# Fewer and wider transfers of each head quad, ahead of the weight pieces: a change to a fused mLSTM and expert kernel

### What is the reference?

```python
for t in range(S):                                   # mLSTM, for every batch and head
    m_new = maximum(f_gate[t] + m, i_gate[t])
    f_stab, i_stab = exp(f_gate[t] + m - m_new), exp(i_gate[t] - m_new)
    m = m_new
    C = f_stab * C + i_stab * outer(v[t], k[t])
    n = f_stab * n + i_stab * k[t]
    y[t] = sigmoid(o_gate[t]) * (C @ q[t]) / maximum(abs(n @ q[t]), 1)
x = y as [3072 tokens, 320]
x = ((x @ w1) * (x @ w2)) @ w3 @ w_out               # 320 -> 1024 -> 1024 -> 320
out = maximum(maximum(x @ u1, x @ u2), x @ u3) @ u_out   # 320 -> 768 -> 320
```

### What does the change do?

What it does, part by part:

- Keys and queries (head size on the partitions) lie side by side in one array and come in one transfer (qk_s, rows of 4096 bytes). Token keys and output gates come in another (kg_s, 1280 bytes a row; in the last chunk the gates alone), with a semaphore of their own (kg_in). Values are laid out in memory with 42 columns a head and come as 672 contiguous bytes a row; the two columns of ones are written by GpSimd afterwards (set_ones, a multiply of ones by ones), and attend waits for that (ones_ok) in place of val_in.
- load_decay and the rows of keys and queries no longer wait for kw_ok and gate_ok; only the kg transfer does. tanh and weigh_keys wait for kg_in.
- In the prologue SP issues pieces 0 and 1 in turn k = 2, after w3(3), decay 4 and (piece 1) the store of the later decays; piece k - 1 in turn k; pieces 7 and 8 only in the first body, after quad (1, 1).
- ScalarE: weights of k + 1 before its gate, product_hi(0) at the end of turn 3 in place of the start of turn 4, piece_hi(k - 2) for k from 2. VectorE: piece_lo(k - 3) for k from 3, and the last one after the loop, before the last normaliser.
- GpSimd: for k from 1 the mask of k + 1 before the keys of k; then the ones of k.
- TensorE: steps (4,0) and (4,1) take tiles 0 and 1 of both first, then tiles 2 and 3.

```diff
             def load_rows(c, k, rows):
-                slot, sm = k % 2, quad_in[k % 2]
-                sp.dma_start(k_s[0:rows, slot, :], kT[c, k, 0:rows, :]).then_inc(sm, 16)
-                sp.dma_start(q_s[0:rows, slot, :], qT[c, k, 0:rows, :]).then_inc(sm, 16)
-                if not final(c):
-                    sp.dma_start(kn_s[:, slot, :], kn[c, k]).then_inc(sm, 16)
-                sp.dma_start(og_s[:, slot, :], og[c, k]).then_inc(sm, 16)
+                slot = k % 2
+                sp.dma_start(qk_s[0:rows, slot].rearrange("r a n -> r (a n)"), qkT[c, k, 0:rows, :]).then_inc(quad_in[slot], 16)
             def first_quad(k):
                 wait(sp, s["scored"], k - 1)
-                wait(sp, s["kw_ok"], k - 1)
-                wait(sp, s["gate_ok"], k - 1)
                 load_rows(0, k, DIM)
+                load_keys(0, k)
             def load_quad(c, k):
                 n = quad(c, k)
                 wait(sp, s["weighted"], n - 1)
+                load_decay(c, k)
+                load_rows(c, k, ST)
+                load_keys(c, k)
+
+            def load_keys(c, k):
+                n, slot = quad(c, k), k % 2
+                w0 = HQ * DIM if final(c) else 0
                 if not final(c):
                     wait(sp, s["kw_ok"], n - 1)
                 wait(sp, s["gate_ok"], n - 1)
-                load_decay(c, k)
-                load_rows(c, k, ST)
+                sp.dma_start(kg_s[:, slot, w0:KGW], kg[c, k, :, w0:KGW]).then_inc(kg_in[slot], 16)
             def load_values(c, k):
                 n, slot = quad(c, k), k % 2
                 wait(sp, s["attended"], n - 1)
-                sp.dma_start(vn_s[:, slot, :, 0:DIM], vn[c, k].rearrange("t (h d) -> t h d", d=DIM)).then_inc(val_in[slot], 16)
+                sp.dma_start(vn_s[:, slot].rearrange("p h d -> p (h d)"), vn[c, k]).then_inc(val_in[slot], 16)
...
             load_decay(0, 2)
-            load_piece(0)
             load_decay(0, 3)
-            load_piece(1)
             for k in range(2, QUADS):
...
                 if k == 2:
+                    load_piece(0)
                     sp.wait_ge(s["rest_ok"], 4 + REST)
...
-                if k < N_AB:
-                    load_piece(k)
-            for n in range(N_AB, N_AB + NSTAGE):
-                load_piece(n)
+                load_piece(k - 1)
...
+                    if isinstance(c, int) and c == 0 and k == 1:
+                        for n in range(QUADS - 1, N_AB + NSTAGE):
+                            load_piece(n)
...
+            def set_ones(c, k):
+                pool.wait_ge(val_in[k % 2], once_loaded(c, k))
+                pool.tensor_tensor(vn_s[:, k % 2, :, DIM:DN], one_s[:], one_s[:], ALU.mult).then_inc(s["ones_ok"], 1)
...
             for k in range(QUADS):
+                if k >= 1 and k + 1 < QUADS:
+                    mask(0, k + 1)
                 weigh_keys(0, k)
-                if k + 1 < QUADS:
-                    mask(0, k + 1)
+                set_ones(0, k)
+                if k == 0:
+                    mask(0, 1)
...
-                pe.wait_ge(val_in[slot], 16 * (c * (QUADS // 2) + k // 2 + 1))
+                pe.wait_ge(s["ones_ok"], n + 1)
...
-            steps_after = [[(0, 1), (1, 0)], [(1, 1), (2, 0)], [(2, 1), (3, 0)], [(3, 1)], [(4, 0), (4, 1)],
+            steps_after = [[(0, 1), (1, 0)], [(1, 1), (2, 0)], [(2, 1), (3, 0)], [(3, 1)],
+                           [(4, 0, range(2)), (4, 1, range(2)), (4, 0, range(2, 4)), (4, 1, range(2, 4))],
                            [(5, 0), (5, 1)], [(6, 0)], [(6, 1)]]
...
             for k in range(QUADS):
-                if k == 4:
-                    product_hi(0)
                 if k >= 1:
                     first_out(k - 1)
                 if k == 2:
                     rest_of_gates()
                 if k + 1 < QUADS:
+                    first_weights(k + 1)
                     first_gate(k + 1)
-                    first_weights(k + 1)
-                if 1 <= k <= N_AB:
-                    piece_hi(k - 1)
+                if k == 3:
+                    product_hi(0)
+                if k >= 2:
+                    piece_hi(k - 2)
...
                 if k >= 1:
                     weigh(0, k)
-                    if 2 <= k <= N_AB + 1:
-                        piece_lo(k - 2)
+                    if k >= 3:
+                        piece_lo(k - 3)
                     normaliser(0, k - 1)
                     gate_out(0, k - 1)
+            piece_lo(N_AB - 1)
             normaliser(0, QUADS - 1)
```

More of the change, by code:

```diff
@@ L56 @@
 STAGE_W = FF1
-LOADS = 5
+KGW = 2 * HQ * DIM
 MASKED = -1.0e30
@@ L69, in wait, with build @@
         eng.wait_ge(sem, count)
-def build(nc, qT, kT, kn, vn, og, ig, fg, wab, w3T, wout1, wmax, wout2, out):
+def build(nc, qkT, kg, vn, ig, fg, wab, w3T, wout1, wmax, wout2, out):
     with ExitStack() as ctx:
@@ L248, in quad_loaded, with once_loaded @@
             if isinstance(c, int) and c == 0:
[L249 to L252, removed]
+                return 16 * (k // 2 + 1)
+            return 16 * (2 * (c * (QUADS // 2) + k // 2 + 1) - QUADS // 2)
+        def once_loaded(c, k):
+            return 16 * (c * (QUADS // 2) + k // 2 + 1)
         def decay(c, k):
@@ L431, in _ @@
         def _(pool):
-            pool.memset(k_s[0:Z_ROWS], 0.0).then_inc(s["zero_ok"], 1)
-            pool.memset(q_s[0:Z_ROWS], 0.0).then_inc(s["zero_ok"], 1)
+            pool.memset(qk_s[0:Z_ROWS], 0.0).then_inc(s["zero_ok"], 1)
             pool.memset(ident[:], 1.0).then_inc(s["ident_ok"], 1)
@@ L442, in _ @@
                                pattern=[[1, L]], channel_multiplier=-1).then_inc(s["causal_ok"], 1)
-            pool.memset(vn_s[:], 1.0).then_inc(s["ones_ok"], 1)
+            pool.memset(one_s[:], 1.0).then_inc(s["one_ok"], 1)
             pool.memset(row_sel[:], 1.0).then_inc(s["row_sel_ok"], 1)
@@ L474, in mask @@
                 pool.tensor_tensor(d4, d4, causal[:].unsqueeze(1).broadcast_to([P, HQ, L]), ALU.add).then_inc(s["masked"], 1)
+            def set_ones(c, k):
+                pool.wait_ge(val_in[k % 2], once_loaded(c, k))
+                pool.tensor_tensor(vn_s[:, k % 2, :, DIM:DN], one_s[:], one_s[:], ALU.mult).then_inc(s["ones_ok"], 1)
             def weigh_keys(c, k):
                 n, slot = quad(c, k), k % 2
-                if isinstance(c, int) and c == 0:
-                    pool.wait_ge(quad_in[slot], quad_loaded(c, k))
+                pool.wait_ge(kg_in[slot], once_loaded(c, k))
                 wait(pool, s["attended"], n - 1)
@@ L652, in product_step @@
                               w1o_raw[:, k, :], k == 0, k == AB_TILES - 1)
-                if j == W3_TILES - 1:
+                if j == W3_TILES - 1 and 3 in tiles:
                     last.then_inc(s["wk_done"], 1)
@@ L676, in _ @@
                 for step in steps_after[k]:
-                    if step == (4, 0):
+                    if step == (4, 0, range(2)):
                         pe.wait_ge(s["gcol_rest"], 3)
@@ L1187, in dims, with spaced @@
         return np.concatenate([x.reshape(CHUNKS, QUADS, DIM, HQ * L)] * PARTS, axis=2)
+    def spaced(x):
+        return np.pad(x.reshape(CHUNKS, QUADS, L, HQ, DIM), ((0, 0),) * 4 + ((0, DN - DIM),)).reshape(CHUNKS, QUADS, L, HQ * DN)
     a = inputs
     laid = {
-        "qT": dims(a["q"]), "kT": dims(a["k"]), "kn": steps(a["k"]), "vn": steps(a["v"]), "og": steps(a["o_gate"]),
+        "qkT": np.concatenate([dims(a["k"]), dims(a["q"])], axis=3),
+        "kg": np.concatenate([steps(a["k"]), steps(a["o_gate"])], axis=3), "vn": spaced(steps(a["v"])),
         "ig": a["i_gate"].reshape(BH, SEQ), "fg": a["f_gate"].reshape(BH, SEQ),
```

23 lines of the change are left out of this document (14 added, 9 removed).

### Where does the old version spend its time?

How to read it: one execution, slowest core, us unless ns; L and a number is a source line. 1 busy time by engine, 2 the same in 40 slices (tenths; PEclk the granted TensorE clock), 3 DMA queues, 4 the chain that set the end, 5 groups by cost and what they waited for, 6 DMA issues and landing times.

```text
span 692.2 us, 10650 instructions
## 1 busy us (share of the span) xinstructions
PE 681.4 (98%) x3456; PEld 563.6 (81%) x3456; DVE 395.8 (57%) x855; ACT 284.6 (41%) x600; POOL 90.8 (13%) x108
## 2 busy tenths in 40 slices
PE   8999999999999999999999999999999999999997
PEld 6777888888888888888888888888888888887785
DVE  7367888754667743676743576753566743322422
ACT  2355766332645422654432555422555422322211
POOL 4231232020123100021200031100011000000000
PEclk9999999999999999999999999999999999999999
DMA  8987576060454410354410245410154100100001
GB/s 251 312 245 190 151 212 191 20 162 1 128 138 122 116 39 0 103 138 139 120 37 0 89 123 138 140 38 0 53 142 117 48 1 1 38 1 0 1 1 38
DMA packets 69070, 65.51 MB, mean 95 GB/s; under 512 B 30076, under 2 KB 46780, under 8 KB 69036
## 3 DMA queue, kind: packets, MB, share of 16 engines
q1 hardware_dynamic: 68668, 64.64, 33.5%
q10 hardware_dynamic: 368, 0.44, 0.2%
HBM read 57.80 MB, written 4.03 MB: 89 GB/s over the span
## 4 chain that ended last, share of the span: by engine, by line
PE 92%; DVE 2%; DMA 2%; ACT 1%; SPq 1%; issue 0%; DVEq 0%; ACTq 0%
PE ring L503 54%; PE acc L503 24%; PE ybank L503 10%; PE sbank L503 3%; DMA og_s<-in_og 2%; PE tbank L594 1%; PE tbank L503 1%; DMA g_f<-in_fg 0%; DVE x1T L1142 0%; DVE gm L1024 0%; DVE hid L1043 0%; DVE sc_s L947 0%; ACT gm L732 0%; ACT decay L748 0%; DVE ab_rem L932 0%
## 5 line engine op out<-in xcount | busy, mean ns | idle before, releaser
L503 PE MATMUL ring<-x1T,mx_hi 128*128 128x512 f32 x432 | 152.8, 394 | 0.3 <-ACT left L732 0.2
L503 PE MATMUL ring<-xT,ab_hi 128*128 128x512 f32 x384 | 136.8, 397 | 0.0
L732 ACT ACTIVATE gm<-hid 128x512 fp32r<-128x512 f32 x84 | 53.1, 632 | 168.3 <-DVE hid L1043 130.0
L474 POOL TENSOR_TENSOR decay_s<-decay_s,causal 128x512 f32<-128x512 f32 x41 | 53.9, 1314 | 421.1 <-DMA og_s<-in_og 415.0
L503 PE MATMUL acc<-gm,wp 128*128 128x512 f32 x384 | 97.8, 396 | 0.6 <-DVE gm L1024 0.4
L503 PEld LDWEIGHTS ring<-x1T,mx_hi 128*128 128x128 f32 x432 | 81.2, 188 | 18.3 <-ACT left L732 0.7
L732 ACT ACTIVATE left<-ring 128x512 f32<-128x512 f32 x84 | 49.9, 593 | 92.4 <-PE ring L503 92.4
L503 PEld LDWEIGHTS acc<-gm,wp 128*128 128x128 f32 x384 | 71.6, 188 | 17.8 <-ACT gm L732 0.8
L1024 DVE TENSOR_TENSOR gm<-hid,gm 128x512 fp32r<-128x512 f32 x84 | 59.1, 703 | 46.5 <-ACT gm L732 46.5
L503 PEld LDWEIGHTS ring<-xT,ab_hi 128*128 128x128 f32 x384 | 72.3, 188 | 15.0 <-DVE hid L1031 0.3
L503 PE MATMUL ring<-x1T,mx_lo 128*128 128x512 f32 x216 | 84.2, 390 | 0.0
(11 more groups left out here) (150 smaller groups left out, 886.7 us busy)
## 6 DMA issues: line engine op xcount, KB each, us to landing
decay_s<-phi_d SPq DMA_DIRECT2D x41, 256.0 KB, 4.0
k_s<-in_kT SPq DMA_DIRECT2D x40, 240.0 KB
q_s<-in_qT SPq DMA_DIRECT2D x40, 240.0 KB
og_s<-in_og SPq DMA_DIRECT2D x48, 80.0 KB
vn_s<-in_vn SPq DMA_DIRECT2D x48, 80.0 KB, 2.4
w_raw<-in_w3T SPq DMA_DIRECT2D x7, 512.0 KB, 5.8
kn_s<-in_kn SPq DMA_DIRECT2D x40, 80.0 KB
out_y<-stage SPq DMA_DIRECT2D x12, 256.0 KB, 2.1
```

What stands on the lines that cost most here:

```text
L474: pool.tensor_tensor(d4, d4, causal[:].unsqueeze(1).broadcast_to([P, HQ, L]), ALU.add).then_inc(s["masked"], 1)
L503: return pe.matmul(o, l, r, start=start, stop=stop)
L732: return act.activation(o, i, ACT.Copy)
```

### How long did it take before?

| | us |
|---|---|
| median of 3 runs | 694.55 (694.39 to 694.87) |
| the profiled execution | 694.11 |
| its span in the profile | 692.2 |
| TensorE busy | 681.4 (98%) |
| VectorE, ScalarE, GpSimd busy | 395.8, 284.6, 90.8 |
| prologue, to the first matmul on xT | 64.46 |

### What was predicted before the run?

TensorE was taken as the bound, busy 681.4 of 692.2 us. Gains 0.66 + 0.51 + 1.16 + 0.8 = 3.13 off 694.11 gave 690.98, with 0.44 added 691.4; own range 690.6 to 692.2, with rivals 690.7 to 694.0.

### Did it help?

The edit saved 0.55% of the run time.

The changed kernel takes 690.31 us (median of 16 runs, 689.02 to 695.02) against 694.78 for the kernel before beside it (16 runs, 693.03 to 696.74): ratio 0.9945, interval 0.9928 to 0.9962. On the 694.55 of the forecast that is 690.7, against the 691.4 forecast. Faster, near the forecast, and, as the rest shows, partly for reasons that the prediction did not have.

The account below looks back on a forecast made before the run.

Parts of the forecast that it names:

- Part 1: Prologue transfers: with pieces moved back, TensorE's waits for w1o (0.66 us) and quad 3's rows (0.51) both go.
- next late at both places: nothing on the load side: Prologue, after the first two waits go: no load is next late there, only TensorE's own order.
- Part 6: Start of chunk 0: earlier quad loads cut first xT matmul to first block1_out from 9.26 to 8.45; gain 0.8 us.
- Part 2: Prologue, step (4,0): earlier gate, earlier product_hi(0) and reordered tiles remove the 1.16 us wait for tbank, margin 3 us.
- Part 3: Prologue, ScalarE and VectorE: splitting pieces one turn later costs nothing; the last piece_lo, 1.22 us, fits in slack of 2.74.
- Part 4: SP's waits: piece 5 ahead of quad 7's rows could delay its scores; taken as zero, with 0 to 2 us kept.
- rival A: SP loop before quad 7: a new wait of 1 to 2 us for late rows, 692.4 to 693.4; 20%.
- Rival B: Prologue: full queue, so w3(3), w1o(3) or quad 4's gate land as now; 0.5 to 1.5 won, 693.0 to 694.0; 12%.
- Part 5: GpSimd: 48 new multiplies writing ones, 0 to 0.45 us each, 0.1 taken; attend not delayed, nothing won or lost.
- C: VectorE, held by GpSimd, empties banks or starts chunk 0 late; half of 1.16 and 0.8 left, 692.4; 8%.
- D: GpSimd's order: keys and ones behind the next mask, late decays hold five attends, 7.0 us in all, 698.4; 10%.
- Chunk periods unchanged: Loops: chunk periods stay at 106.6 us; a change would break the argument that the loop is closed to this change.

Follow-up runs that it names:

- e5: The changed kernel itself run once more, nothing altered: median 689.66 us over 5 runs, ratio 0.9938 to the kernel before.
- e2: Changed kernel, with piece 2 issued after the rows and keys of quad 4 instead of before them: 690.05 us, ratio 0.9933 to the kernel before.
- e9: Changed kernel with piece 2 behind quad 4's rows, but old order of steps (4,0), (4,1) and product_hi(0) back in turn 4: 689.90 us, ratio 0.9930.
- e1: Changed kernel, with quad (0,1)'s rows, keys and values issued after the wait for the phi store and its decay row: 691.78 us, ratio 0.9974.
- e8: Changed kernel with piece 2 behind quad 4's rows, and each quad's ones written by four GpSimd instructions instead of one: 689.33 us, ratio 0.9943.
- e7: Kernel before, plus one unused tile of 32 bytes per partition that shifts all later tiles: 694.17 us, ratio 1.0004.
- e3: Kernel before with only the new orders, all quad rows still in separate transfers: 693.22 us, ratio 0.9971.
- e4: Changed kernel with the old orders, keeping merged transfers and GpSimd's ones: 695.21 us, ratio 1.0008 to the kernel before.
- e6: Changed kernel with quad (0,1) behind the phi store and its decay row, and piece 2 behind quad 4's rows: 690.46 us, ratio 0.9945.

### Why was the prediction right, and where it wasn't?

**The total.** Forecast 691.4, with 690.6 to 692.2 as its own range; measured 0.9945 x 694.55 = 690.7. Right in sign and size. In the profiled run, however, only 1.4 of the 3.13 came, and in e5 4.5. The median lies where it does because about two runs in three are like e5. That it came so near the forecast is partly luck: the gains were larger than worked out, and a loss that the sum doesn't have, the late rows of quad 4, took a part of them back in some of the runs.

**Part 1, the first two waits.** Both went, as worked out, and nothing took their place there. But "next late at both places: nothing on the load side" was wrong one quad further: the rows of quad 4 came 1.82 late. Nor did the queue empty: the DMA share is 1.06 from 20 to 40 us in the changed kernel and 1.04 in e5, where the prediction wanted to see less than 0.9 somewhere. And the sum took the printed idle time as the cost of the two waits, 0.66 + 0.51 = 1.17. From attend 1 to the scores of quad 3 it was 31.76 - 22.55 = 9.21 before and is 30.30 - 22.67 = 7.63 in e5, 1.58 less. For the third, printed 1.16, it is 42.90 - 36.17 = 6.73 from the scores of quad 4 to attend 4 before, against 5.31 in e5: 1.42. The three were worth 3.00, not 2.33 (in e5 attend 1 starts 0.12 later and the stretch between is 0.05 longer, which leaves the 2.83 of the ledger): a printed wait is smaller than the shift that it causes, here by 0.2 to 0.3 each, for the same reason that Part 6 gives for the chunk start. Having used it there, I should have used it here.

**Part 2, the third wait.** The outcome was right, the working wasn't. It timed quad 4's gate at 33.5 from "issued some 2 us earlier, behind less". ScalarE in the changed kernel:

```profile
36.87 0.34 ACT L756 ACTIVATE gate<-kg_s 128x160 f32<-128x160 f32 x1 [4.57 <-DMA kg_s<-in_kg]
```

It is not earlier than in the earlier trace rows (36.15) but 0.7 later. The step that failed is the issue time: the gate's rows were issued at 28.03, where the earlier trace rows have 28.47, so 0.44 sooner and not 2. The 1.7 that SP had lost at its first decay was made up by then: w3(3) is issued at 17.10, before at 17.11. But the values of quad 3 wait for attend 1 as before and go at 24.21 (before 24.00), and behind them stand the 1.80 of piece 2's two issues. With piece 2 out of the way the gate runs at 33.48 (e2), the 33.5 of the prediction. The prediction worked out what stood before quad 3 and quad 7, and never did it for quads 4 to 6. And the reordering that it credited with 1.16 is worth nothing once the rows are early (e9).

**Part 3.** Nothing came of the pieces split later; VectorE's last piece hid as said.

**Part 4, rival A.** The mechanism (a piece in front of a quad's rows on SP) was half right and its place wrong: I gave it to quad 7 alone, with 0 to 2 us, by way of SP's wait for piece_lo. Piece 2 goes into a buffer that is still free and waits for nothing; its 512 KB in a full queue are enough. At quad 7 it cost 0, 0.28, 0.49, 0.74 or 1.00 in various runs, at quad 4 1.82. The price was mis-sized too, for want of the clock: 1.82 of wait cost 3.5. Rival B was half true as well: for quad 4 SP issued the last rows 0.44 sooner, and they landed later than before.

**A term that was missing**: SP's own early issues delay ScalarE's small store of phi. The decay that waits for it is issued at 11.49 (e5) or 12.34 (changed kernel) instead of 10.65, and meanwhile the queue runs low. From 8 to 20 us, in the kernel before and in the changed one (columns as above):

```profile
8.00:20.00 12.00, 12.00 (x63) 9.30 (x63) 11.19 (x25) 3.37 (x12) 3.40 (x4) 1.00 0.94 301
```

```profile
8.00:20.00 12.00, 12.00 (x64) 9.38 (x64) 8.65 (x20) 3.32 (x13) 2.63 (x4) 1.00 0.78 242
```

These 59 GB/s over 12 us are 0.7 MB, an estimate, that cross later. I had read only what is in front of a load on its own queue, not what SP's loads do to a store on another. e1 shows the effect on the store, e2 that the wait at quad 4 goes without it.

**Part 5, rivals C and D.** 0.1 per instruction was taken; the mean is 0.665, above the upper bound of 0.45. The bound came from one row, the shortest kind: over the whole trace of before, the same weighing of keys takes 0.636 on the mean of 40, and that mean, a line of the grouped view, was the one to take. Nothing hangs on it: e8 nearly doubled that work with no effect, and no attend waited for it. Neither C nor D was seen. Of the two SBUF readers on VectorE and GpSimd: q_lo at the chunk start takes 0.93 in the changed kernel, beside GpSimd's mask of 65.98 to 67.28, where it was 1.13 before and 0.68 away from it. It still agrees with what the Trainium skill (SBUF — State Buffer, Who interferes with whom) says, and by that rule the ones could have cost VectorE their own length, 31.9 us; VectorE's busy time is 395.3 against 395.8 before, so none of that is seen. It need not be VectorE that is held: in e5 q_lo took 0.67 at 63.58, and GpSimd's mask beside it, from 63.45, took 2.56 instead of about 1.3.

**Part 6, the chunk start.** Forecast 8.45, measured 8.20 and 8.37; before 9.26. Right, by the mechanism given: the mask of (1,0) starts at 62.49 (59.36 in e5) instead of 66.17, and q_hi no longer waits. Of the dates given as signs, the first matmul on xT at 62.1 and the mask before 61, both came about in e5 (61.63, 59.36) and neither in the profiled run (65.13, 62.49), which had lost 3.5 us at quad 4.

**The loops.** "Chunk periods unchanged" was to be the test that they are closed to the change, and it failed by a little: 106.49 to 106.57 in the middle chunks instead of 106.57 to 106.60. Most of the 0.66 to 0.89 lies in the two chunks behind them: 103.91 and 90.33 instead of 104.18 and 90.75. The step that failed is an unwritten one, that the same instructions take the same time wherever their tiles lie (e7). Against it stands the longer gap before the last attend, 0.15 a chunk in three chunks.

### What carries over to other kernels?

When a transfer is moved ahead in a full queue, work out the landing of every transfer that it passes, on the other queues too, and not only of the two that showed a wait. Price a wait by the start-to-start distance to the next milestone against one without the wait, and look at the granted clock behind it: here 1.82 us of idle cost 3.5. And run such a kernel often enough to see its second group of runs: five runs of e5 showed none of it. The version to prefer is the one with the fewest such runs (e2's move, one in 42), even where the medians are the same.

### What did the hardware show that I had not expected?

- **Clock behind a wait.** A wait of 1.82 (changed kernel) and one of 2.28 (e3) in TensorE's work were each followed by about 3.4 us at half clock; one of 2.37 (e4) and those of 1.00 and 1.05 (e9, e6) were not. So these lengths alone don't order the cases; what decides stays open. The stretch around e4's wait of 2.37 (columns as above) shows clock 1.00 throughout:

```profile
27.00:31.00 4.00, 1.63 (x6) 1.06 (x6) 1.87 (x6) 0.57 (x3) 0.00 (x0) 1.00 1.06 205
31.00:40.00 9.00, 8.65 (x56) 6.72 (x54) 3.16 (x7) 4.97 (x14) 3.75 (x6) 1.00 0.97 313
```

- **Addresses and pace.** 32 bytes of unused space changed the mean of 288 equal matmuls from 397 to 394 ns, and the time from the last chunk's first xT matmul to its first x1T matmul from 45.09 to 44.79 us. The fourteen profiles divide by it: 45.09 and 45.07 without the shift (before, e3), 44.78 to 44.83 in the twelve with it.
- **A store held by loads of another queue.** With quad 1's loads issued by SP ahead of ScalarE's store of phi, SP could go on 0.8 us (e5) and 1.7 us (changed kernel) later than before; with them behind its landing (e1) it went on at 10.72, against 10.65 before.
- **Order of waits.** Before the last attend of the middle chunks, TensorE's start came 0.10 us sooner (0.22 to 0.12) when the wait that ends last also stood last. The kernel before shows 0.07 with the old order, so the order is not all of it.
- **GpSimd's smallest instructions.** One on 128 x 8 elements took 0.20 us at 64.13 and 0.64 at 68.11 in the same kernel, 0.665 on the mean.
